# Attention and two MLPs on one core: work around a batch's start reordered, weight remainders split by halves, three weight sums moved to VectorE

## The edit

In pass 0, the pair of attention that gets its local scores has them computed ahead of the first local transposes of the slot, not behind them. At a batch's start the products that need the batch's last pair (`k = KT - 1`) come last, for gate and value tile alike; for batch 0 the gate's products with the first two pairs move into the last round, in place of filler matmuls. ScalarE moves the first transposes of such a slot ahead of the gate. The remainder of weight unit 2 of pass 0 goes from GpSimd to VectorE. In passes 1 to 5 the tables of high parts and remainders are laid anew, remainders by halves; the first two products wait for the half that they read; some units are prepared in the new pass's first chunk and not in the last chunk of the pass before, and three sets of weight sums go from GpSimd to VectorE there.

```diff
@@ -86,13 +86,27 @@
 SLOT_HI = {0: [4], 1: [5], 2: [6], 3: [7]}
-SLOT_LO_ON_DVE = {1: [3], 2: [4], 3: [5, 6], 4: [7]}
-SPLIT_IN = {2: {2: [0], 3: [1]}, 3: {3: [0]}, 4: {2: [0]}, 5: {2: [0]}}
-SPLIT_BEHIND = {3: [1], 4: [1], 5: [1]}
-SPLIT_NEXT = {1: {0: [2], 1: [3]}, 2: {0: [2], 1: [3]}, 3: {0: [2]}, 4: {0: [2]}, 5: {}}
+SLOT_LO_ON_DVE = {0: [2], 1: [3], 2: [4], 3: [5, 6], 4: [7]}
+HI_IN = {2: {2: [0]}, 3: {2: [0]}, 4: {2: [0]}, 5: {2: [0]}}
+HI_BEHIND = {2: [1], 3: [1], 4: [1, 2], 5: [1]}
+HI_SUM = {2: {1: [2], 2: [3]}, 3: {1: [2]}}
+HI_NEXT = {1: {1: [3]}}
+LO_IN = {2: {2: [(0, 0), (0, 1)]}, 3: {2: [(0, 0), (0, 1)]}}
+LO_BEHIND = {4: [(0, 0), (0, 1), (1, 0), (1, 1)], 5: [(0, 0), (0, 1), (1, 0), (1, 1)]}
+LO_SUM = {2: {0: [(1, 0), (1, 1)], 1: [(2, 0), (2, 1)], 2: [(3, 0), (3, 1)]},
+          3: {0: [(1, 0), (1, 1)], 1: [(2, 0), (2, 1)]}, 4: {1: [(2, 1)]}}
+LO_NEXT = {1: {0: [(2, 0), (2, 1)], 1: [(3, 0), (3, 1)]}, 4: {0: [(2, 0)]}}
+SUMS_ON_DVE = {2: {0: [2], 1: [3]}, 3: {0: [2]}}
+def sums_on_dve(ps, i):
+    return any(i in units for units in SUMS_ON_DVE.get(ps, {}).values())
@@ -104,12 +118,12 @@
-UNITS = [[("in", f, [3072, 0, 1024, 2048][f], 2 * KT * P) for f in range(NF[0])]
+UNITS = [[("in", f, [5376, 0, 1024, 2048][f], 2 * KT * P) for f in range(NF[0])]
          + [("out", m, W_COLS - (MT - m) * NF[0] * P, NF[0] * P) for m in range(MT)]]
...
 def in_at(ps, i):
-    return ([5376, 3584, 0, 1792] if gated(ps) else [3584, 0, 1792])[i]
+    return ([3584, 5376, 0, 1792] if gated(ps) else [3584, 0, 1792])[i]
@@ -649,7 +663,6 @@
                 split_x_lo(g, n - 2)
-                first_weight_lo(g, nc.gpsimd, 2)
                 split_x_lo(g, n - 1)
@@ -686,12 +699,12 @@
             g.wait_ge(s_win[i], win_loads(ps, i))
-            nc.gpsimd.tensor_tensor(block(5), block(7), block(4), ALU.add).then_inc(s_usum[i], 1)
+            engine.tensor_tensor(block(5), block(7), block(4), ALU.add).then_inc(s_usum[i], 1)
             g.wait_ge(s_usum[i], before + 1)
-            nc.gpsimd.tensor_tensor(block(6), block(5), block(1), ALU.subtract).then_inc(s_usum[i], 1)
-            nc.gpsimd.tensor_tensor(block(7), block(1), block(7), ALU.subtract).then_inc(s_usum[i], 1)
+            engine.tensor_tensor(block(6), block(5), block(1), ALU.subtract).then_inc(s_usum[i], 1)
+            engine.tensor_tensor(block(7), block(1), block(7), ALU.subtract).then_inc(s_usum[i], 1)
             g.wait_ge(s_usum[i], before + 2)
-            nc.gpsimd.tensor_tensor(block(3), block(2), block(6), ALU.subtract).then_inc(s_usum[i], 1)
+            engine.tensor_tensor(block(3), block(2), block(6), ALU.subtract).then_inc(s_usum[i], 1)
@@ -742,7 +755,7 @@
             if i < PAIRS:
-                return mlp_ps[0][:, DT * k:DT * (k + 1)]
+                return mlp_ps[1][:, DT * k:DT * (k + 1)]
             first = DT * DS + 6 * TJ + DT * k
@@ -852,7 +865,7 @@
             for _ in range(n):
-                nc.tensor.matmul(mlp_ps[1][:, 0:LOC], ident16[:, :],
+                nc.tensor.matmul(mlp_ps[0][:, 0:LOC], ident16[:, :],
                                  mask[:, 0:TJ, :].rearrange("p j k -> p (j k)"), start=True, stop=True)
@@ -862,9 +875,13 @@
                 pe_scores_loc(pe, n + 1)
+            if n == PAIRS:
+                pe_keep_busy(2)
+                pe_first_in(pe, 0, 0, 0, 0, 0, KT - 2)
             if n > 0:
                 pe_turn_ds(pe, n - 1, 0)
-                pe_keep_busy(4)
+                if n < PAIRS:
+                    pe_keep_busy(4)
                 pe_turn_ds(pe, n - 1, 1)
@@ -883,12 +900,12 @@
                 pe_values_ds(pe, i)
+            for i in pairs_in(0, g):
+                pe_scores_loc(pe, i)
             for i in pairs_in(4, g):
...
                 pe_scores_ds(pe, i)
-            for i in pairs_in(0, g):
-                pe_scores_loc(pe, i)
             pe_mlp(pe, *mlp_at(g), 1)
@@ -941,23 +958,38 @@
         def pe_mlp(pe, it, cp, j, part):
-            order = bank_order(it)
+            starts_batch = j == 0 and cp == 0
+            if j < NF[0] and not starts_batch:
+                pe_first_in(pe, it, cp, j, part, 0, KT)
+            elif j == 0:
+                if part or it > 0:
+                    pe_first_in(pe, it, cp, 0, part, 0, KT - 1)
+                else:
+                    pe_first_in(pe, it, cp, 0, part, KT - 2, KT - 1)
+                if part:
+                    for tile in range(2):
+                        pe_first_in(pe, it, cp, 0, tile, KT - 1, KT)
+            else:
+                pe_first_out(pe, it, cp, j - NF[0], part * NF[0] // 2, (part + 1) * NF[0] // 2)
+        def pe_first_in(pe, it, cp, j, part, k0, k1):
             c = 2 * it + cp
-            if j < NF[0]:
+            _, _, a, _ = UNITS[0][j]
+            pos = 2 * j + part
+            if k0 == 0:
                 if c == 0:
                     pe.wait_ge(s_firstlo[j], 1)
-                _, _, a, _ = UNITS[0][j]
-                pos = 2 * j + part
                 wait_bank(pe, it, cp, pos)
-                for k in range(KT):
-                    if j == 0 and part == 0:
-                        pe.wait_ge(s_xlo, 2 * (PAIRS * it + k) + cp + 1)
-                    last = split_products(mlp_bank(it, pos), a + (k * 2 + part) * P,
-                                          (xin[:, x_slot(it, cp), 0, k, :], xin[:, x_slot(it, cp), 1, k, :]),
-                                          k == 0, k == KT - 1)
+            for k in range(k0, k1):
+                if j == 0 and part == 0:
+                    pe.wait_ge(s_xlo, 2 * (PAIRS * it + k) + cp + 1)
+                last = split_products(mlp_bank(it, pos), a + (k * 2 + part) * P,
+                                      (xin[:, x_slot(it, cp), 0, k, :], xin[:, x_slot(it, cp), 1, k, :]),
+                                      k == 0, k == KT - 1)
+            if k1 == KT:
                 last.then_inc(s_in if part else s_gate, 1)
-            else:
-                pe_first_out(pe, it, cp, j - NF[0], part * NF[0] // 2, (part + 1) * NF[0] // 2)
@@ -990,8 +1022,9 @@
                 pe.wait_ge(s_oplo, 7 * g + NEEDED.index(p) + 1)
-            if c == 0 and p == 2:
-                pe.wait_ge(s_ulo[j], 2 * units_up_to(ps, j))
+            if c == 0 and p in (2, 5):
+                pe.wait_ge(s_ulo[j], 2 * units_up_to(ps, j) - (p == 2))
             if p == 2:
@@ -1184,13 +1217,19 @@
                 act_move_ds(a, i, 1)
+            starts_batch = g % BATCH_SLOTS == 0
+            if starts_batch:
+                for i in pairs_in(4, g):
+                    act_move_loc1(a, i)
             act_mlp(a, *mlp, "gate")
...
             for i in pairs_in(4, g):
-                act_move_loc1(a, i)
+                if not starts_batch:
+                    act_move_loc1(a, i)
                 act_move_loc2(a, i)
@@ -1328,6 +1367,9 @@
                 act_snap1(a, g, n)
+            if c == 0:
+                for i in HI_SUM.get(ps, {}).get(j, []):
+                    act_unit_hi(a, ps, i)
             if gated(ps) and j % 2 == 0:
@@ -1355,13 +1397,11 @@
             if c == NC - 1 and ps + 1 < PASSES:
-                for i in SPLIT_IN[ps + 1].get(j, []):
+                for i in HI_IN[ps + 1].get(j, []):
                     act_unit_hi(a, ps + 1, i)
             if c == 0:
-                for i in SPLIT_NEXT[ps].get(j, []):
-                    if (ps, i) != (1, 2):
-                        act_unit_hi(a, ps, i)
+                for i in HI_NEXT.get(ps, {}).get(j, []):
+                    act_unit_hi(a, ps, i)
                 if j in (last - 2, last - 1):
@@ -1374,7 +1414,7 @@
             if c == NC - 1 and ps + 1 < PASSES:
-                for i in SPLIT_BEHIND.get(ps + 1, []):
+                for i in HI_BEHIND.get(ps + 1, []):
                     act_unit_hi(a, ps + 1, i)
@@ -1533,13 +1573,12 @@
-        def dve_unit_lo(d, ps, i):
+        def dve_unit_lo(d, ps, i, k):
             n = units_up_to(ps, i)
-            at = in_at(ps, i)
-            for k, (lo, hi) in enumerate(zip(HALF_UNIT, HALF_UNIT[1:])):
-                d.wait_ge(s_uhi[i], 2 * (n - 1) + k + 1)
-                nc.vector.tensor_tensor(w_lo[:, at + lo:at + hi], w_raw[:, at + lo:at + hi],
-                                        w_hi[:, at + lo:at + hi].bitcast(F32), ALU.subtract).then_inc(s_ulo[i], 1)
+            at, lo, hi = in_at(ps, i), HALF_UNIT[k], HALF_UNIT[k + 1]
+            d.wait_ge(s_uhi[i], 2 * (n - 1) + k + 1)
+            nc.vector.tensor_tensor(w_lo[:, at + lo:at + hi], w_raw[:, at + lo:at + hi],
+                                    w_hi[:, at + lo:at + hi].bitcast(F32), ALU.subtract).then_inc(s_ulo[i], 1)
@@ -1624,6 +1663,9 @@
                 dve_c11(d, g, n)
+            if c == 0:
+                for i, k in LO_SUM.get(ps, {}).get(j, []):
+                    dve_unit_lo(d, ps, i, k)
             if gated(ps) and j % 2 == 1:
@@ -1646,11 +1688,13 @@
             if c == NC - 1 and ps + 1 < PASSES:
-                for i in SPLIT_IN[ps + 1].get(j, []):
```

(27 more changed lines are left out.)

## The program it belongs to

```python
def _attn_ref(q, k, v):            # q, k, v: 4 batches x 8 heads x 576 x 64
    ...
    out_d = sm_attn(q_d, k_d, v_d)             # q, k, v averaged over groups of 4 positions
    out_up = np.repeat(out_d, factor, axis=2)
    mask = np.abs(pos[:, None] - pos[None, :]) < factor
    scores = scale * np.matmul(q, k.transpose(0, 1, 3, 2))
    scores = np.where(mask, scores, -1000000000.0)
    ...
    return out_up + out_local

def _moe_ref(x, w_gate, w_val, w_out):         # x: 2304 x 512, d_ff 1536
    g = x @ w_gate
    silu = g * (1.0 / (1.0 + np.exp(-g)))
    return silu * (x @ w_val) @ w_out

def _moe2_ref(x, w_in, w_out):                 # d_ff 2048
    h = np.maximum(x @ w_in, 0.0)
    return h * h @ w_out

def reference(...):                            # attention, then both MLPs in turn
    x = attn_out.transpose(0, 2, 1, 3).reshape(B * S, H * D)
    x = _moe_ref(x=x, **moe_kwargs)
    return _moe2_ref(x=x, **moe2_kwargs)
```

## The kernel as it stood

| what | value |
|---|---|
| median of 3 runs | 935.19 us (934.59 to 935.87) |
| the profiled execution, its own time | 935.13 us |
| the profiled execution, its span | 933.3 us |
| TensorE matmul busy | 912.6 us, 98% |
| VectorE busy | 650.1 us, 70% |
| ScalarE busy | 403.6 us, 43% |
| GpSimd busy | 226.2 us, 24% |
| chain that ended last | PE 79%, DVE 9%, ACT 5%, issue 2%, POOL 2% |

### Its profile

One profiled execution on the slowest core, in us unless ns is written; L12 is line 12 of the kernel. 1 busy time (PEld: TensorE's weight loads), 2 busy tenths in 40 slices (PEclk: granted clock), 3 DMA queues, 4 the chain that ended last, 5 costly groups with the idle time before them and its releaser, 6 DMA issues.

```text
span 933.3 us, 17255 instructions
## 1 busy us (share of the span) xinstructions
PE 912.6 (98%) x6764; PEld 879.2 (94%) x6764; DVE 650.1 (70%) x1111; ACT 403.6 (43%) x733; POOL 226.2 (24%) x279
## 2 busy tenths in 40 slices
PE   8899999999999999999999999999999999999998
PEld 5688999898999999999999999999999999999998
DVE  7855655564476757776757699585879676878775
ACT  3654545454346343546344445141535242435331
POOL 5963545343262000422000223000323000302000
PEclk9999999999999999999999999999999999999999
DMA  9933333231241020331211140010332020221422
GB/s 229 272 107 104 104 98 88 80 84 45 79 137 53 17 59 10 102 102 35 99 38 68 47 154 5 1 35 1 102 102 65 4 63 6 80 66 48 136 68 68
DMA packets 70881, 71.38 MB, mean 76 GB/s; under 512 B 27280, under 2 KB 58000, under 8 KB 70800
## 3 DMA queue, kind: packets, MB, share of 16 engines
q1 hardware_dynamic: 68496, 65.55, 23.9%
q10 hardware_dynamic: 2304, 4.72, 1.4%
HBM read 56.10 MB, written 14.16 MB: 75 GB/s over the span
## 4 chain that ended last, share of the span: by engine, by line
PE 79%; DVE 9%; ACT 5%; issue 2%; POOL 2%; SPq 1%; DMA 1%; ACTq 0%; DVEq 0%; POOLq 0%
PE mlp_ps L939 12%; PE mlp_ps L941 11%; PE mlp_ps L940 11%; PE sc L939 5%; PE sc L941 5%; PE sc L940 5%; PE xp L941 4%; PE xp L939 4%; PE xp L940 4%; PE sd L939 2%; PE sd L941 2%; PE sd L940 2%; PE sc L769 2%; PE tr L788 2%; PE tr L939 2%
## 5 line engine op out<-in xcount | busy, mean ns | idle before, releaser
L1319 ACT ACTIVATE wh_hi<-hbuf 128x384 fp32r<-128x384 f32 x144 | 72.4, 524 | 85.8 <-DVE hbuf L1605 61.1
L689 POOL TENSOR_TENSOR w_raw<-w_raw 128x256 f32<-128x256 f32 x16 | 17.1, 1066 | 355.5 <-DMA w_raw<-w_in 355.5
L1613 DVE TENSOR_TENSOR wh_lo<-hbuf,wh_hi 128x384 fp32r<-128x384 f32 x144 | 76.1, 561 | 24.1 <-ACT wh_hi L1319 20.6
L1568 DVE TENSOR_TENSOR ring<-ring_raw,ring 128x768 fp32r<-128x768 f32 x96 | 90.8, 970 | 0.0
L1268 ACT ACTIVATE ring<-ring_raw 128x768 fp32r<-128x768 f32 x96 | 75.3, 836 | 28.9 <-DVE ring_raw L1562 28.6
L939 PE MATMUL mlp_ps<-ring,w_hi 128*128 128x384 f32 x240 | 80.7, 336 | 2.4 <-DVE vbuf L1581 1.9
L941 PE MATMUL mlp_ps<-ring,w_lo 128*128 128x384 f32 x240 | 80.3, 334 | 0.0
L940 PE MATMUL mlp_ps<-ring,w_hi 128*128 128x384 f32 x240 | 80.3, 334 | 0.0
L939 PE MATMUL mlp_ps<-wh_hi,w_hi 128*128 128x384 f32 x216 | 73.3, 339 | 2.6 <-DVE wh_lo L1613 1.5
L940 PE MATMUL mlp_ps<-wh_lo,w_hi 128*128 128x384 f32 x216 | 72.3, 335 | 0.0
L941 PE MATMUL sc<-wh_hi,w_lo 128*128 128x384 f32 x216 | 72.2, 334 | 0.0
(11 more groups left out here) (202 smaller groups left out, 2711.7 us busy)
## 6 DMA issues: line engine op xcount, KB each, us to landing
ring_raw<-x_whole SPq DMA_DIRECT2D x24, 384.0 KB, 3.7
ring_raw<-y_whole SPq DMA_DIRECT2D x24, 384.0 KB, 3.8
qk_sb<-qT SPq DMA_DIRECT2D x16, 288.0 KB, 2.9
qk_sb<-kT SPq DMA_DIRECT2D x16, 288.0 KB, 3.8
v_grp<-v SPq DMA_DIRECT2D x32, 144.0 KB
x_whole<-x_f ACTq DMA_DIRECT2D x16, 288.0 KB, 2.5
y_whole<-ypart SPq DMA_DIRECT2D x3, 1536.0 KB, 5.7
v_win<-v SPq DMA_DIRECT2D x64, 64.0 KB, 2.8
```

The source lines that it names most:

```text
L689: nc.gpsimd.tensor_tensor(block(5), block(7), block(4), ALU.add).then_inc(s_usum[i], 1)
L1319: nc.scalar.activation(hi[:, f, t, :], hbuf[:, e, :], ACT.Copy).then_inc(s_shhi, 1)
L1568: nc.vector.tensor_tensor(ring[:, SLOTS[g][p], 1, :, :], whole(g, p), ring[:, SLOTS[g][p], 0, :, :].bitcast(F32), ALU.subtract).then_inc(s ...
L1613: nc.vector.tensor_tensor(lo[:, f, t, :], hbuf[:, e, :], hi[:, f, t, :].bitcast(F32), ALU.subtract)\
```

## Forecast, written ahead of the run

TensorE was taken to bound the kernel, with matmuls filling 912.6 of 933.3 us. Pass 0's 3.5 us plus 2.5 us at pass ends, less 0.7 us of new waits, gave about 5.3 us: 929.9 us, between 926.8 and 934.0.

## Measured

New time over old: 0.9903, so faster.

The changed kernel takes 926.6 us (median of 4 runs, 926.13 to 926.91) against 935.53 us (934.59 to 937.03) beside it: a ratio of 0.9903, 95% interval 0.9885 to 0.992, so about 9 us faster. The forecast was 929.9 us with a lower bound of 926.8: the direction was right, the gain was larger by two thirds, and the time lies just outside the range.

What follows compares the result with a forecast made beforehand.

Steps and rivals of the forecast that it cites:

- the start of batch 0: Pass 0, 40 to 50 us: value tile's products fill part of the wait for the last pair's remainder; 2 us won.
- the later waits of pass 0: Two later batches' waits, 0.8 us, go almost wholly; scores ahead of transposes hide perhaps 1 of 1.5 us.
- the ends of the passes: Passes 1 to 5: VectorE's remainders move out of the way of work TensorE awaits; 2.5 of 3.1 us won.
- the first chunks: Passes 2 and 3: VectorE's added sums and remainders cause about 0.7 us of new waits.
- two terms of pass 0: Start of batch 0, 2 us, and the later batches' and probabilities' waits; together taken as about 3.5 us.
- the last pair's products: Pass 0 batch starts: other products fill waits for the last pair's remainder; 2 us at batch 0, 0.8 us later.
- The clock term: Pass 0, 40 to 50 us: half speed for a third of the stretch loses about 1.7 us; recovery left uncertain.
- the later batches' waits: Pass 0, two later batches: waits for the last pair's remainder, 0.8 us, go almost wholly.
- the order of the scores: Pass 0: scores ahead of transposes hide perhaps 1 of the 1.5 us waited for normalised probabilities.
- The other side: First chunks: VectorE overloaded, about 1.5 us stall in each of five groups, time about 937.4 us; slower given 0.06.

Runs made afterwards that it cites:

- pass 0 alone: The kernel before with only the pass 0 hunks of the change; 930.68 us against 935.54 us, ratio 0.9951.
- the passes alone: The changed kernel with pass 0 put back as before, so only passes 1 to 5 are new; 931.13 us, ratio 0.9951.

## Review

### Why the prediction was right in direction and wrong in size

The change made the kernel 9 us faster (926.6 us, ratio 0.9903, interval 0.9885 to 0.992); the forecast was 5.3 us, to 929.9 us, with 926.8 us as the lower bound. The main cause of the outcome is that TensorE, the engine that bounds the kernel, stops less often: its recorded idle time fell by 4.0 us and its busy time by 5.0 us more. Of the 5.0 us, an estimate from the rows below, 2.7 us are the surcharge of 11 stops fewer, 1.4 us the clock and 0.3 us two fillers; 0.6 us are not assigned. The forecast counted, beside the clock, the idle time alone.

Term by term, by the two traces: the start of batch 0 was put at 2.0 us and brought 1.6 us; the later waits of pass 0 at 1.8 us and brought 3.4 us; the ends of the passes at 2.5 us and brought 5.65 us; the first chunks at 0.7 us and cost 1.7 us. The prediction's two terms of pass 0 add to 3.8 us, and it took 3.5 us; with 3.8 us it would have said 929.6 us.

**What was right.** TensorE bounds both kernels (98% busy). The mechanisms were the ones named: the last pair's products last, scores ahead of transposes, remainders of VectorE out of the ends of the passes, and a repayment in the first chunks. The two parts add: pass 0 alone took 930.68 us, the passes alone 931.13 us, against 935.54 us. The clock term was sized well: it was put at 1.7 us, and with filler matmuls in the wait of the old kernel the clock stayed at its full level and 1.4 us were won by it. That this might not be gained was said too: in both profiles of the changed kernel the clock did stay up, but the mean clock of its ten timed executions shows a fall somewhere in six, and these took 926.5 us on average where the four others took 925.7 us.

**The step that failed: a stop was priced at its idle time.** The forecast's sum took 0.8 us for the later batches' waits, 1 of the 1.5 us waited for normalised probabilities, and 2.5 of 3.1 us of idle time at the ends of the passes. But a stop costs more than the gap the profile shows. This is the one at 408.9 us in the kernel before (start us, us, what, idle before it):

```profile
407.98 0.34 PE L941 MATMUL xp<-wh_hi,w_lo 128*128 128x384 f32 x1
408.87 0.44 PE L939 MATMUL mlp_ps<-wh_hi,w_hi 128*128 128x384 f32 x1 [0.55 <-DVE ypart L1670]
409.15 0.34 PE L940 MATMUL mlp_ps<-wh_lo,w_hi 128*128 128x384 f32 x1
409.33 0.34 PE L941 MATMUL mlp_ps<-wh_hi,w_lo 128*128 128x384 f32 x1
```

In an unbroken stream these matmuls start 0.17 to 0.18 us apart, each beginning before the one ahead is done (the profile gives each 0.34 us). Without the stop the matmul of the second row would have started at 408.15 us; it started 0.72 us later, and the next one 0.28 us behind it and not 0.17 us. So 0.83 us are lost, where the profile says 0.55 us idle: 0.28 us more. Of these, 0.17 us is the overlap of two matmuls, which the idle time does not count, and 0.11 us the slower second step. The Trainium skill, "TensorE: Matmul & The Clock Gate", section "Step-by-step: what each phase is for", says that one matmul's drain overlaps the next one's fill. The trace agrees in so far as each matmul of the stream begins before the one ahead is done.

The surcharge is no accident of one stop. In passes 1 to 5 the two traces have 26 stops, and each lost 0.24 to 0.29 us beyond its idle time. The stops there went from 16 to 10 and their idle time from 5.92 to 3.53 us; with the surcharges the loss fell from 10.2 to 6.3 us, 3.9 us, and 3.9 us is what the passes won. In pass 0 it is 0.2 to 0.3 us: with only the scores put first the kernel won 0.68 to 0.71 us at each of three waits of 0.49 to 0.50 us. The five stops of the later batches, 2.23 us by their idle time, were worth 3.43 us, and the sum had 1.8 us for them.

**The ends of the passes: 2.5 us counted, 5.65 us won.** Beside the surcharge, the sum took only three stretches. It left out the 0.57 us at 540 to 550 us and the stops at the ends of passes 3 and 4, which brought 1.14 us. Here the lighter VectorE at the ends counts, and the three sets of weight sums moved off GpSimd: with them put back on GpSimd 1.7 us of the gain went, at the ends of passes 1 and 2, where two steps of VectorE beside these sums lasted 1.1 us and not 0.55 us.

**The first chunks: 0.7 us counted, 1.71 us paid back.** The cause was named rightly as VectorE's added work. Two things bear on its size. The second half of each remainder stands ahead of the step that frees the snapshot buffer, into which ScalarE copies a product for VectorE's combining steps; with the half moved behind that step, 1.2 us came back in pass 2. And in passes 3 and 4 GpSimd's remainders of the output weights stop VectorE's steps with two SBUF operands, one of them for 2.18 us where 0.55 us is usual. With GpSimd's work in pieces of 256 columns the longest was 1.10 us, and the passes gained 1.2 us. The kernel before had these hold-ups too (up to 2.17 us), but TensorE then waited 0.10 us where it now waits 0.93 us, since it now reaches that place 9.3 us earlier and VectorE only 7.65 us.

**Two terms that are one.** The sum took the last pair's products and the order of the scores as two gains. They are not two: the first alone made the kernel slower (937.77 us, ratio 1.0023, interval 1.0011 to 1.0034), since TensorE then reached the local transposes 0.9 us before they were ready at each later batch. The second alone won 2.6 us, both together 4.9 us.

**The other side.** The way to a slower kernel, VectorE overloaded in the first chunks, did not come in the changed kernel. Its price is real all the same: with the remainders behind the combining steps and not ahead of them, TensorE waited 10.8 us for them and the time was 936.83 us.

### What to carry to other kernels

Price a stop of the bounding TensorE at its idle time and a surcharge, measured from start to start of its matmuls: here 0.2 to 0.3 us each, 2.7 of 9.0 us for a change with 11 short stops fewer. When a wait is to go, look at what the engine reaches next and whether that is ready; a reordering may be worth something only with its neighbour. When a step of VectorE lasts far longer than its usual time, look at what GpSimd ran beside it before looking for a dependency, and compare with the kernel before.

### What the runs showed of the hardware beyond that

- The 128x384 steps of VectorE with two operands in SBUF that were held up lasted until 0.4 us past the end of the GpSimd instruction that ran when they started (all 11 of one line, in either kernel), and the profile counts that as busy, not idle: 0.55 us became up to 2.18 us. Steps with an operand in PSUM kept their 0.55 us.
- It goes both ways: a GpSimd sum of 128x256, 0.74 us otherwise, took 1.06 us when such a step had begun just before it, and 0.42 us on VectorE.
- Shorter GpSimd instructions limit the single hold-up (1.10 us at most with 256 columns) but do not end it, as the next piece holds up the next step.
- After TensorE stood idle at batch 0's start the granted clock was at the lower level (1.2 GHz) for part of the next microseconds, in some kernels' profiles and not in others with like waits: with waits of 0.61 and 1.75 us, or 0.76 and 2.30 us, it stayed up, with 2.73 us, or 1.78 us, or 0.82 and 2.66 us, it fell. It also fell in the profiles of three kernels that have the changed kernel's order at that place (waits up to 2.24 and 2.42 us), and the mean clock shows a fall somewhere in six of the changed kernel's own ten timed executions. What decides between these is left open.
